# Attention, expert layer and rational layer on one core: five low parts of weights on GpSimd, and a reordered router

## The edit

Five of the first expert's eight low parts are made by GpSimd, placed behind its last work for the heads, and no more by VectorE in the router and in `chunk_starts`; VectorE waits once for all five before the experts. In the router the copies `OF` and `EXC` and the float index `idx_f` go, `upper_b` takes 1 from the triangle so that the inclusive scan can be used, the norm's half goes into the exponential's scale, the 1e-9 becomes a ninth column of `EX`, and one step of the gate's three parts goes. The number of chunks of each expert comes from one comparison with all sizes instead of five in a row; the count `ready_n` moves behind it into `chunk_starts`. Choices of the first six tiles and four of the squares move from the last head to behind it. The unused products of TensorE in the router are tied one by one to steps of VectorE.

```diff
+            pool.wait_ge(oh_done, 3 * HEADS)
+            for p in range(5):
+                nc.gpsimd.tensor_tensor(LOW[0][:, p, :], RAW[0][:, p, :], HIGH[0][:, p, :].bitcast(F32), ALU.subtract).then_inc(w_low, 1)
+
             pool.wait_ge(rows_out, 48)
...
-            spare(6)
+            spare(5)
...
-            for _ in range(12):
-                nc.tensor.matmul(obank, ones_b[:, :], PK[:, 0:2, :].rearrange("p t r -> p (t r)"), start=True, stop=True)
+            def in_step(signal, steps, n=1):
+                for step in steps:
+                    pe.wait_ge(signal, step)
+                    for _ in range(n):
+                        nc.tensor.matmul(obank, ones_b[:, :], PK[:, 0:2, :].rearrange("p t r -> p (t r)"), start=True, stop=True)
+            in_step(idx_pe, (1,), 2)
+            in_step(r_dve, range(SHIFTED - 5, SHIFTED + 1))
+            in_step(r_act, (SQUARES + 2,))
+            in_step(r_dve, range(SHIFTED + 1, SHIFTED + 5))
...
+            in_step(r_dve, (SHIFTED + 6, SHIFTED + 7))
+            in_step(gate_in, (1,), 2)
+            transposes(0, 2)
             idle(6)
-            transposes(0, 3)
-            idle(9)
...
-                        if end and par == 0 and i in (0, 5):
+                        if end and par == 0 and i in (0, 3):
                             act.wait_ge(xo_done, GROUPS // 2)
-                            square(i // 5)
-                        if far and i < GT:
-                            square(2 + i)
+                            square(i // 3)
...
-            square(JT - 1)
+            square(2)
+            square(3)
             for n, t0, t1 in ((0, 0, GT - 1), (1, GT - 1, GT)):
...
+                square(4 + n)
...
-            nc.scalar.activation(EX[:, :, :], LG[:, :, :], ACT.Exp).then_inc(r_act, 1)
+            nc.scalar.activation(EX[:, :, 0:E], LG[:, :, :], ACT.Exp, scale=2.0).then_inc(r_act, 1)
...
-                follows(nc.vector.tensor_tensor(OF[:, :, ts].rearrange("p e t -> p t e"), eq, b_.unsqueeze(2).to_broadcast(wide), ALU.is_equal))
-                follows(nc.vector.tensor_copy(OE[:, :, ts], OF[:, :, ts]))
+                follows(nc.vector.tensor_tensor(OE[:, :, ts].rearrange("p e t -> p t e"), eq, b_.unsqueeze(2).to_broadcast(wide), ALU.is_equal))
...
-                        if far and i in (0, 3):
-                            choices(0, i // 3)
...
+            choices(0)
             dve.wait_ge(rs_done, 2 * GROUPS)
...
-            follows(nc.vector.tensor_tensor(flat(EXC), flat(INC), in_tiles, ALU.subtract))
...
-            follows(nc.vector.tensor_reduce(idx_f[:, :], PS[:, 0:2, 0:2], AX.X, ALU.add))
-            nc.vector.tensor_copy(idx[:, :], idx_f[:, :]).then_inc(idx_ready, 1)
+                nc.vector.tensor_reduce(idx[:, :], PS[:, 0:2, 0:2], AX.X, ALU.add).then_inc(idx_ready, 1)
...
-            follows(nc.vector.tensor_tensor(c_, c_, nrm[:, :], ALU.add))
-            follows(nc.vector.tensor_scalar(c_, c_, 0.5, 1e-6, ALU.mult, ALU.add))
+            follows(nc.vector.scalar_tensor_tensor(c_, nrm[:, :], 2e-6, c_, ALU.add, ALU.add))
...
-            follows(nc.vector.tensor_scalar(c_, c_, 1e-9, None, ALU.add))
...
-            low_piece(0, 0, 0)
...
-                low_piece(0, 0, 2)
...
-                low_piece(0, 0, 3)
...
-                low_piece(0, 0, 4)
+                follows(nc.vector.scalar_tensor_tensor(ends, first, float(LC), chunks, ALU.is_lt, ALU.mult))
+                follows(nc.vector.tensor_reduce(chunks[:, 0:1], ends, AX.X, ALU.add))
+                follows(nc.vector.tensor_copy(ready_n, chunks[:, 0:1]))
...
             cut_chunk(0)
-            low_piece(0, 0, 1)
             chunk_starts()
+            dve.wait_ge(w_low, 5)
```

More of the change, by code:

```diff
@@ L42 @@
 SQUARES = 2 * JT
-ONEHOTS, SHIFTED = 24, 39
+ONEHOTS, SHIFTED = 22, 35
 WHY = "counts and offsets of a partition of the tokens"
@@ L86, in program @@
         row_at = EQ[0:1, :, :].rearrange("p t e -> p (t e)")[:, 0:2 * E].bitcast(I32)
-        OF, one96 = (sb(n, [P, E, NT]) for n in ("OF", "one96"))
+        one96 = sb("one96", [P, E, NT])
         OE = sb("OE", [P, E, NT], BF16)
@@ L149, in program @@
         nrm, pos_f = (rsb(n, [P, NT]) for n in ("nrm", "pos_f"))
-        EX = rsb("EX", [P, NT, E])
-        INC, EXC, RK = (rsb(n, [P, E, NT]) for n in ("INC", "EXC", "RK"))
+        EX = rsb("EX", [P, NT, E + 1])
+        INC, RK = (rsb(n, [P, E, NT]) for n in ("INC", "RK"))
         PK = rsb("PK", [P, NT, CH], BF16)
         GP = rsb("GP", [P, NT, 3], BF16)
-        rest = rsb("rest", [P, 2, NT])
-        idx_f = rsb("idx_f", [P, 2])
+        rest = rsb("rest", [P, NT])
         idx = rsb("idx", [P, 2], I32)
@@ L1090, in _ @@
                         high_piece(w, 0, p).then_inc(w_high, 1)
+                    pool.wait_ge(rows_known, 1)
                     ready = nc.values_load(ready_n, engines=[pool.engine], min_val=1, max_val=E + 6, skip_runtime_bounds_check_because=WHY) & 4095
@@ L1212, in partial_logits, with choices @@
                 follows(nc.vector.tensor_reduce(LG[:, t0:t0 + JT, :], parts.rearrange("p t h e -> p t e h"), AX.X, ALU.add))
-            def choices(t0, part=None):
+            def choices(t0):
                 ts = slice(t0, t0 + JT)
@@ L1219, in choices @@
                 lg, eq = LG[:, ts, :], EQ[:, ts, :]
[L1220 to L1225, removed]
+                follows(nc.vector.tensor_reduce(a, lg, AX.X, ALU.max))
+                follows(nc.vector.tensor_tensor(eq, lg, a.unsqueeze(2).to_broadcast(wide), ALU.is_ge))
+                follows(nc.vector.tensor_tensor(eq, eq, desc8.unsqueeze(1).to_broadcast(wide), ALU.mult))
                 follows(nc.vector.tensor_reduce(b_, eq, AX.X, ALU.max))
-                follows(nc.vector.tensor_tensor(OF[:, :, ts].rearrange("p e t -> p t e"), eq, b_.unsqueeze(2).to_broadcast(wide), ALU.is_equal))
-                follows(nc.vector.tensor_copy(OE[:, :, ts], OF[:, :, ts]))
+                follows(nc.vector.tensor_tensor(OE[:, :, ts].rearrange("p e t -> p t e"), eq, b_.unsqueeze(2).to_broadcast(wide), ALU.is_equal))
             def low_piece(w, par, p):
@@ L1269, in steps @@
                             partial_logits(0, H)
-                        if end and par == 0 and i == 5:
-                            follows(nc.vector.tensor_copy(upper_b[:, :], upper))
+                        if end and par == 0 and i == 0:
+                            follows(nc.vector.tensor_scalar(upper_b[:, :], upper, -1.0, None, ALU.add))
                             follows(nc.vector.memset(ones_b[:, :], 1.0))
+                        if end and par == 0 and i == 2:
                             follows(nc.vector.memset(one96[:, :, :], 1.0))
                             follows(nc.vector.memset(table[:, :, :, :].rearrange("p r e n -> p (r e n)").bitcast(F32), 0.0))
-                        if far and i in (0, 3):
-                            choices(0, i // 3)
                         if far and i == 4:
@@ L1333, in _ @@
             a, b_, c_, d_ = (t12[:, n, :] for n in range(4))
-            lg, eq, ex = LG[:, :, :], EQ[:, :, :], EX[:, :, :]
+            lg = LG[:, :, :]
             over = lambda x: x.unsqueeze(2).to_broadcast(wide)
+            follows(nc.vector.memset(EX[:, :, E:E + 1], 1e-9))
             dve.wait_ge(r_pe, 1)
@@ L1340, in _ @@
             follows(nc.vector.tensor_tensor_scan(flat(INC), flat(one96), in_tiles, 0.0, ALU.mult, ALU.add))
-            follows(nc.vector.tensor_tensor(flat(EXC), flat(INC), in_tiles, ALU.subtract))
             dve.wait_ge(r_pe, 2)
-            follows(nc.vector.tensor_tensor(flat(RK), PS[:, 5, 0:E * NT], flat(EXC), ALU.add))
-            follows(nc.vector.tensor_tensor(flat(RK), flat(RK), flat(OF), ALU.mult))
+            follows(nc.vector.tensor_tensor(flat(RK), PS[:, 5, 0:E * NT], flat(INC), ALU.add))
+            follows(nc.vector.tensor_tensor(flat(RK), flat(RK), flat(OE), ALU.mult))
             follows(nc.vector.tensor_reduce(pos_f[:, :], RK[:, :, :].rearrange("p e t -> p t e"), AX.X, ALU.add))
@@ L1351, in _ @@
             dve.wait_ge(idx_pe, 1)
-            follows(nc.vector.tensor_reduce(idx_f[:, :], PS[:, 0:2, 0:2], AX.X, ALU.add))
-            nc.vector.tensor_copy(idx[:, :], idx_f[:, :]).then_inc(idx_ready, 1)
+            with nc.allow_low_precision(reason="both terms and the sum are whole numbers"):
+                nc.vector.tensor_reduce(idx[:, :], PS[:, 0:2, 0:2], AX.X, ALU.add).then_inc(idx_ready, 1)
             dve.wait_ge(r_act, SQUARES + 1)
@@ L1365, in _ @@
             dve.wait_ge(r_act, SQUARES + 2)
-            follows(nc.vector.tensor_reduce(c_, ex, AX.X, ALU.add))
-            follows(nc.vector.tensor_scalar(c_, c_, 1e-9, None, ALU.add))
+            follows(nc.vector.tensor_reduce(c_, EX[:, :, :], AX.X, ALU.add))
             nc.vector.reciprocal(XO[:, :, GCOL], c_).then_inc(scaled, 1)
@@ L1371, in _ @@
             follows(nc.vector.tensor_copy(GP[:, :, 0], XO[:, :, GCOL]))
[L1372 to L1385, removed]
```

(29 more changed lines are left out.)

## The program it belongs to

```python
xn = x / (norm(x) + 1e-6);  en = emb / (norm(emb) + 1e-6)
logits = xn @ en.T / tau
expert_idx = argmax(logits, axis=1)
probs = exp(logits - logits.max(-1)); probs /= probs.sum(-1) + 1e-9
gate_w = probs[arange(N), expert_idx]
for e in range(8):
    mask = expert_idx == e
    h = maximum(x[mask] @ w1[e], 0.0)
    out[mask] = gate_w[mask, None] * (h @ w2[e])
# then h = out @ w_in;  g = P(h) / (Q(h) + 1e-6);  result = g @ w_out
```

## Baseline

| | |
|---|---|
| time, median of 3 runs | 761.61 us |
| profiled execution: its own time, its span | 763.09 us, 761.3 us |
| busy, share of the span | TensorE 97%, VectorE 83%, ScalarE 64%, GpSimd 50% |
| mean granted TensorE clock | 0.995 |
| chain that ended last | TensorE 80%, VectorE 9%, "issue" 4%, ScalarE 3%, transfers 2% |
| VectorE low parts of weights (L1232), 128x1024 | 75 of them, 109.4 us, mean 1476 ns |
| GpSimd high parts of weights (L1006), 128x1024 | 80 of them, 103.1 us, mean 1308 ns |
| GpSimd subtractions of 128x512 (L1104) | 47 of them, 62.1 us, mean 1322 ns |

### Profiler output for the unedited kernel

The page is one execution under the profiler, slowest core; times in us unless marked ns, Lnnn a source line. Parts: engine busy times, 40 slices in busy tenths (PEclk is TensorE's granted clock), DMA queues, the critical chain, the costliest instruction groups (busy, mean ns, idle before and its releaser), DMA issues.

```text
span 761.3 us, 13534 instructions
## 1 busy us (share of the span) xinstructions
PE 737.2 (97%) x4310; PEld 638.2 (84%) x4315; DVE 630.1 (83%) x1055; ACT 487.4 (64%) x936; POOL 378.6 (50%) x347
## 2 busy tenths in 40 slices
PE   8899999999999989899999999999999999999996
PEld 4799999999999875788888888878888888888884
DVE  5788888888888978987777777999999887787775
ACT  5778878778877873333334333377778776777673
POOL 3867766776656406844325543962552332224222
PEclk9999999999999999999999999999999999999998
DMA  9411111111130039567745567320000000001001
GB/s 261 120 32 33 42 31 45 38 31 31 42 119 36 1 125 300 167 227 251 249 156 173 193 235 252 134 88 2 0 1 1 28 28 1 1 0 42 14 2 55
DMA packets 70149, 68.28 MB, mean 90 GB/s; under 512 B 31704, under 2 KB 55128, under 8 KB 70112
## 3 DMA queue, kind: packets, MB, share of 16 engines
q1 hardware_dynamic: 67104, 60.31, 25.4%
q0 software_dynamic: 2080, 7.29, 2.6%
q10 hardware_dynamic: 928, 0.23, 0.1%
HBM read 56.99 MB, written 10.83 MB: 89 GB/s over the span
## 4 chain that ended last, share of the span: by engine, by line
PE 80%; DVE 9%; issue 4%; ACT 3%; DMA 2%; POOL 0%; SPq 0%; DVEq 0%; POOLq 0%; ACTq 0%
PE PS L613 11%; PE PS L615 11%; PE PS L614 11%; PE PS L619 10%; PE PS L478 8%; PE PS L620 5%; PE PS L452 4%; PE PS L453 4%; PE PS L438 4%; PE PS L437 4%; PE PS L419 3%; PE PS L461 2%; DVE w_low L1232 2%; PE PS L411 1%; DMA w_raw<-in_moe_w 1%
## 5 line engine op out<-in xcount | busy, mean ns | idle before, releaser
L1006 POOL TENSOR_SCALAR w_high<-w_raw 128x1024 fp32r<-128x1024 f32 x80 | 103.1, 1308 | 89.2 <-DMA w_raw<-in_moe_w 75.5
L1104 POOL TENSOR_TENSOR HC<-U,HC 128x512 fp32r<-128x512 f32 x47 | 62.1, 1322 | 162.3 <-ACT HC L930 162.3
L1248 DVE TENSOR_TENSOR PTL<-PS,PTH 128x384 fp32r<-128x384 f32 x192 | 98.1, 552 | 31.9 <-ACT PTH L809 31.5
L809 ACT ACTIVATE PTH<-PS 128x384 fp32r<-128x384 f32 x192 | 83.6, 489 | 42.8 <-PE PS L478 42.1
L1232 DVE TENSOR_TENSOR w_low<-w_raw,w_high 128x1024 fp32r<-128x1024 f32 x75 | 109.4, 1476 | 0.1
L619 PE MATMUL PS<-HC,w_high 128*128 128x512 f32 x256 | 92.0, 401 | 4.0 <-DVE HC L1412 3.8
L619 PE MATMUL PS<-XC,w_high 128*128 128x512 f32 x256 | 90.1, 395 | 1.1 <-DVE HC L1412 1.1
L1161 DVE TENSOR_REDUCE NM<-PS 128x1 f32<-128x768 f32 x96 | 91.0, 949 | 0.0
L783 ACT ACTIVATE PR<-PS,NM 128x768 f32<-128x768 f32 x96 | 87.2, 908 | 1.5 <-DVE NM L1161 1.5
L478 PE MATMUL PS<-consts,PR 128*128 128x128 f32 x576 | 80.6, 276 | 3.4 <-ACT PR L783 3.4
L613 PE MATMUL PS<-w_high,HC 128*128 128x512 f32 x192 | 75.0, 391 | 0.8 <-DVE HC L1532 0.5
(11 more groups left out here) (221 smaller groups left out, 1764.7 us busy)
## 6 DMA issues: line engine op xcount, KB each, us to landing
w_raw<-in_moe_w SPq DMA_DIRECT2D x64, 512.0 KB, 6.8
xs<-xs_dram SPq DMA_DIRECT2D x8, 578.0 KB, 3.8
w_raw<-in_moe_w_in SPq DMA_DIRECT2D x8, 512.0 KB, 6.3
w_raw<-in_moe_w_out SPq DMA_DIRECT2D x8, 512.0 KB, 6.2
QK<-in_q SPq DMA_DIRECT2D x16, 192.0 KB, 3.2
V<-in_v SPq DMA_DIRECT2D x16, 192.0 KB, 2.4
QK<-in_k SPq DMA_DIRECT2D x15, 192.0 KB, 3.4
x_dram<-XO SPq DMA_DIRECT2D x1, 1728.0 KB, 7.3
```

Source lines behind the costliest of these rows:

```text
L1006: return nc.gpsimd.tensor_scalar(HIGH[par][:, p, :], RAW[par][:, p, :], 1.0, 0.0, ALU.mult, ALU.add)
L1248: nc.vector.tensor_tensor(PTL[i // GT][:, 3 * hf:3 * hf + 3, at:at + P], pt_bank[hf].rearrange("p (a q) -> p a q", a=3), PTH[i // GT][:, 3 ...
```

## A guess before measuring

TensorE was taken to bound the kernel (97% busy), the change acting where it is not so. 761.6 us less 2.7 (router) less 2.5 (first chunk) gave 756.4 us, range 753.9 to 759.2.

## Measured

The kernel now needs 0.63% more time.

The changed kernel takes 766.50 us (median of four, 765.80 to 767.52) where the kernel before takes 761.49 us (761.20 to 762.89): a ratio of 1.0063, 95% interval 1.0046 to 1.0081. It is slower by about 5 us. The two traces lie 2.7 us apart only (764.0 and 761.3 us), because the profiled execution of before, 763.09 us, was a long one of its kind and that of after, 765.80 us, the shortest; the traces show where time went, and the medians how much.

What follows compares the result with a forecast made beforehand.

Steps and rivals of the forecast that it cites:

- the first chunk's gain: First expert's first chunk: five low parts moved from VectorE to GpSimd shorten the 3.0 us excess, counted as 2.5 us.
- The router's 2.7 us: Router: TensorE's first expert product starts at 296.1 instead of 298.79 us, 2.7 us earlier.
- a shorter path to the gathered rows: Router: three VectorE steps (copy, subtraction, conversion), each about 0.2 to 0.25 us, leave the path to the gather: 0.7 us.
- 0.5 us saved in the last heads: Last head: squares and choices move out of it, counted as 0.5 us more towards an earlier gather.
- products that no longer stand before the scaled rows: Router: after its gather at 294.31, the second half's scaling waits for warming products at granted clock 0.61; no separate size.
- the gate's path does not end last: Router: three more VectorE steps leave the gate's path, which was said not to end last; no gain counted.
- Later stages shift by the whole: Stages after the first chunk: they start earlier by the full gain of router and first chunk, 2.7 and 2.5 us.
- The rival named: GpSimd's subtractions slow VectorE in the last head (3 us), lower TensorE clock reaches first chunk (4 us): 763.4 us; slower 0.05.

## Review

### Why the prediction was wrong

The forecast was 756.4 us, 5.2 us below the time before; it came to 766.50, and the error lies mostly in one thing it did not weigh.

- **Main cause: a low part of VectorE held behind GpSimd's copies.** The forecast took VectorE's work in the first chunk as what it needs alone, put what GpSimd's copies do to it at nothing, and counted 2.5 us of gain there. With the five low parts gone from VectorE it reached its third remaining one at 308.99 us, 0.26 us after GpSimd had begun eight copies of 128x1024 that follow each other unbroken. The subtraction, 1.21 us alone, took 8.93 us, and TensorE stood 6.87 us. For 4.6 us after that its pairs of products (one with the high part, one with the low) came every 0.64 us instead of every 0.35, at the lower of its two clock levels (granted 0.50 over 318 to 323 us, 1.00 before), about 2.2 us more. The first chunk took 28.8 us from its first product to the next transposes, for 23.1 before. With one wait that lets GpSimd begin only after that low part, the changed kernel took 757.57 us, 0.40% less than the kernel before on the same chip instead of 0.63% more. With the copies begun as early, but each waiting for the last one's end, it took 758.61 us. So the copies' early start costs little; that VectorE was not let in between them is what costs.
- **The size of the first chunk's gain, if nothing holds, was about right.** With GpSimd's copies held in both kernels the chunk took 19.5 us changed and 21.5 unchanged, 2.0 us less; 2.5 were forecast. Against the kernel before as it stands, 23.1 us, it is 3.6 less, but 1.6 of these come from the wait alone.
- **The router's 2.7 us did not come.** The forecast had a shorter path to the gathered rows (0.7 us), 0.5 us saved in the last heads, and the rest from products that no longer stand before the scaled rows; it said that the gate's path does not end last. First, in place of the 0.5 us saved in the last heads the last logits sum came 1.35 us later (0.5 us of it is there already at 250 us, ahead of all that the change touches). The ones-and-triangle setup, moved to where GpSimd subtracts, took 1.00 us instead of 0.22 for the triangle and pushed the one-hots into the next GpSimd subtraction, 0.99 us instead of 0.36; VectorE was 2.1 us later for it, and of that 1.2 were back by the last logits sum, with the squares and choices out of the last head. Second, the path to the gathered rows did get shorter by 0.6 us, but now the gate ended last: ScalarE stood 3.98 us for it and then scaled both halves with no wait for the gather. The unused products tied to VectorE's steps were taken to cost nothing there. The granted clock fell to 0.50 while they ran (0.50 over 290 to 292 us), they queued up in front of the gate's products, and these started 1.3 us after their input was ready; then TensorE stood 0.94 us more after its last unused product before the first expert product. Of 1.1 us that VectorE's chain to the gate's parts had gained nothing was left at the gate's products. From these to the first expert product it went 1.2 us faster than before (5.65 for 6.86 us), so the first expert product came 0.25 us late: 1.35 and 0.1 lost, 1.2 won.
- **What the rest of the change costs in the first chunk was not in the sum.** With all of it but GpSimd's low parts the kernel took 762.55 us for 760.59 of before (ratio 1.0019), a small loss. In that trace 0.4 us of it are there at the first expert product and 1.4 more come in the first chunk: the steps for `ready_n`, moved there from the router, stand before VectorE's first sum, which came 1.9 us later than before, and TensorE waited 2.86 us.
- **"Later stages shift by the whole" did not hold in the traces.** The changed kernel's second and third chunk took 23.1 us each for 23.9 before; VectorE's low parts and GpSimd's copies met less often there. Of 6.0 us lost at the first chunk's end 2.7 were left at the experts' end. With the wait, 3.0 us won at the first chunk's end were 2.4 one chunk later and 4.5 at the experts' end. Whatever shifts a chunk against its weights also changes who meets whom. How much of this is one execution's chance stays open: the traced execution of before was 1.6 us over its median, and by the medians 5.0 us were left.
- **The rival named was the right pair of engines and the wrong place.** It put GpSimd's new subtractions against a busy VectorE in the last head, at a fifth more time and 3 us, and expected the lower clock to reach into the first chunk for 4 more: 763.4 us. In the last heads VectorE's reads from PSUM did not slow at all (two subtractions of 128x384 took 1.02 us beside them as without them). The lower clock did come, but in the router, where it was over before the first expert product (1.00 over 296 to 299 us), and around the 6.87 us wait; the paced products did not carry it into the chunk. That the kernel came out slower, as this rival had it, is no point for its mechanism.

The Trainium skill, "GPSIMD Engine Reference", section "Key points", says that GpSimd shares its SBUF interfaces with VectorE and names as the VectorE instructions that meet it those in a two-port mode and those with two SBUF inputs. The traces agree: the low parts and the one-hots (two SBUF inputs) stretched, the subtractions with a PSUM input did not. The triangle (one SBUF input, 0.22 us alone) stretched too; whether it ran in a two-port mode no trace shows. That section gives no size; here it was anything from the rest of one GpSimd instruction, 0.7 us, to eight in a row, 7.7 us.

### What to carry to other kernels

When work leaves an engine that shares memory access with another, look at what the freed engine will now meet: list every long queue of the other engine behind the point of the change, and ask which operation lands in it. A queue of independent copies on GpSimd can be held until VectorE's urgent SBUF operation is done, or be given a wait between its pieces; either costs a line or two and was worth 0.9 to 1.0% here, 7 to 8 us. In the kernel that had no hold the wait was worth 0.2%. Unused products that are tied to another engine's steps still stand in TensorE's queue, ahead of the product that matters; here each took about 0.43 us at the lower clock. And steps moved off one critical path can land on the next: ask which engine's first step stands behind them there.

### What the hardware showed that was not expected

- One VectorE subtraction of 128x1024 (two SBUF inputs) waited out eight GpSimd copies back to back: 8.93, 8.94 and 9.09 us in three kernels, 1.21 alone, while GpSimd kept its undisturbed 1.01 us a copy. In five other kernels where low parts fell beside the eight copies (before; before and after with the wait; the copies with waits between; the five lows on VectorE) the two took turns, 1.8 to 2.1 us a low part and 1.4 to 1.6 a copy. What picks one or the other is open.
- Five GpSimd subtractions of 128x1024 in a row (11.73 us) held a small VectorE operation (the triangle, 128x128) for 1.8 us of its 2.05, and then let it in; that hold stayed within one of GpSimd's 2.35 us instructions.
- A TensorE kept busy by paced products was at the lower clock. Windows of the changed kernel:

```profile
290.00:292.00 2.00, 2.00 (x6) 0.76 (x5) 1.41 (x8) 0.30 (x2) 1.70 (x2) 0.50 0.75 203
```

It is busy for all of the 2 us, at 0.50; in the kernel before it was busy for 0.30 us of the same stretch, at 1.00, and the clock fell behind that idle time. What made it fall earlier in the changed kernel was not tried.
